# The tile loop of a delta-rule attention: the first tile's state products, the order around its join, the shape of the Grams, and how w2 is loaded

### Which function is being tuned?

```python
# B, H, S, D = 4, 8, 768, 48
k_n = k / (norm(k, axis=-1) + 1e-6)
state = zeros(B, H, D, D)
for t in range(S):
    y[:, :, t] = einsum('bhd,bhde->bhe', q[:, :, t], state)
    v_old = einsum('bhde,bhd->bhe', state, k_n[:, :, t])
    state = state + beta[:, :, t] * einsum('bhd,bhe->bhde', k_n[:, :, t], v[:, :, t] - v_old)
x = y.transpose(0, 2, 1, 3).reshape(3072, 384)
logits = x @ phi                                     # 32 slots
d, c = softmax(logits, axis=0), softmax(logits, axis=1)
slots = (d.T @ x).reshape(8, 4, 384)
slot_out[e] = relu(slots[e] @ w1[e]) @ w2[e]         # w1 (8, 384, 1024), w2 (8, 1024, 384)
x = c @ slot_out
h = x @ w_in                                         # (384, 2048)
out = maximum(0.01 * h, h) @ w_out
```

### What was edited?

1. Tile 0 does without k S and q S: the state is zero there. Its new values are taken from the scaled v itself, and its first output product opens the accumulation.
2. At g = -1 the turns of k and q, the scores and the Grams stand ahead of tile 0's cross terms and join, on TensorE and on ScalarE; at g = 0 the new values stand ahead of tile 1's cross terms. VectorE's mask of the first scores moves to the front of g = -1.
3. A Gram is 16 products of 64x64 (a head and half of the batches each), where it was 8 of 128x128.
4. w2 of the first four experts is loaded by SyncE in 32 pieces of 192 KB, two per tile from tile 1 on, behind the tile's loads of k, q and v.
5. GpSimd scales v at the front of its step and clears the inverse behind its three block products.

```diff
@@ -161,6 +161,8 @@
                 sp.dma_start(ring[part(b), t % depth, :, 0:width], here).then_inc(loaded[t % depth], 16)
+        pieces = [(e, f) for e in range(persistent["first_w2"], persistent["w2_sb"][0].shape[1])
+                  for f in range(persistent["w2_sb"][0].shape[2])]
         for g in range(FIRST - 2, NTILE):
@@ -171,9 +173,16 @@
             if (t := tile(g + 3)) is not None:
-                if t >= RING_V:
-                    sp.wait_ge(resid_ready, t - RING_V + 1)
+                if t == RING_V:
+                    sp.wait_ge(u_full, 1)
+                elif t > RING_V:
+                    sp.wait_ge(resid_ready, t - RING_V)
                 load(v_raw, RING_V, v, t, D, v_loaded)
+            if g >= 1:
+                for i in range(2 * g - 2, min(2 * g, len(pieces))):
+                    e, f = pieces[i]
+                    sp.dma_start(persistent["w2_sb"][0][:, e, f], w2[e].rearrange("(f p) n -> p f n", p=P)[:, f]).then_inc(
+                        persistent["w2_sb_loaded"][0], 16)
         sp.wait_ge(qT_full, NTILE)
@@ -205,13 +214,12 @@
         for g in range(FIRST, NTILE + 1):
-            m = batch_at(g, UNPACK)
-            if m is not None:
-
-                if m:
-                    pool.wait_ge(inv_tok_ready, m)
-                    pool.wait_ge(inv_t_made, m)
-                nc.gpsimd.memset(inv, 0.0).then_inc(inv_clear, 1)
+            if (t := tile(g + 1)) is not None:
+                pool.wait_ge(v_loaded[t % RING_V], 16 * B * (t // RING_V + 1))
+                pool.wait_ge(norm_ready, t // GROUP + 1)
+                own = v_raw[:, t % RING_V]
+                norms = norm_tok[t // GROUP % 2][:].rearrange("p (h a) -> p h a", a=GROUP)[:, :, t % GROUP]
+                nc.gpsimd.tensor_tensor(own, own, norms.unsqueeze(2).to_broadcast([P, H, D]), ALU.mult).then_inc(v_scaled, 1)
             if (t := tile(g + 1)) is not None:
@@ -225,18 +233,17 @@
                 blocks(whole_t[t % 2], slots(inv_t[t // GROUP % 2][:], t), own_batch).then_inc(early_ready, 1)
-                pool.wait_ge(v_loaded[t % RING_V], 16 * B * (t // RING_V + 1))
-                pool.wait_ge(norm_ready, t // GROUP + 1)
-                own = v_raw[:, t % RING_V]
-                norms = norm_tok[t // GROUP % 2][:].rearrange("p (h a) -> p h a", a=GROUP)[:, :, t % GROUP]
-                nc.gpsimd.tensor_tensor(own, own, norms.unsqueeze(2).to_broadcast([P, H, D]), ALU.mult).then_inc(v_scaled, 1)
+            m = batch_at(g, UNPACK)
+            if m is not None:
+
+                if m:
+                    pool.wait_ge(inv_tok_ready, m)
+                    pool.wait_ge(inv_t_made, m)
+                nc.gpsimd.memset(inv, 0.0).then_inc(inv_clear, 1)
             if (t := tile(g - 3)) is not None:
...
                 nc.gpsimd.tensor_copy(logits_tok[:, t, :], x_turn[(t + 1) % 2][:, DM:]).then_inc(logits_kept, 1)
-            if 0 <= g < persistent["w2_sb"][0].shape[1] - persistent["first_w2"]:
-                e = persistent["first_w2"] + g
-                load_expert(pool, persistent["w2_sb"][0][:, e], w2, e, persistent["w2_sb_loaded"][0])
         pool.wait_ge(turn_ready, NTILE)
@@ -273,7 +280,7 @@
             pe.wait_ge(bridge_ready, t + 1)
-            pe.wait_ge(kT_ready, done(g + LEAD + 1))
+            pe.wait_ge(kT_ready, done(g + LEAD + (1 if g >= 0 else 2)))
             for h, c in both:
@@ -282,7 +289,7 @@
             pe.wait_ge(first_ready, t + 1)
-            pe.wait_ge(qT_ready, t + 1)
+            pe.wait_ge(qT_ready, t + 1 if g >= 0 else t + 2)
             for h, c in both:
@@ -290,12 +297,16 @@
         def new_values(g):
-            pe.wait_ge(resid_ready, g + 1)
+            if g:
+                pe.wait_ge(resid_ready, g)
+            else:
+                pe.wait_ge(v_scaled, 1)
             pe.wait_ge(early_ready, g + 1)
             pe.wait_ge(join_ready, g + 1)
+            values = resid[g % 2] if g else v_raw[:, 0]
             for h, c in both:
                 last = nc.tensor.matmul(mixed[half(c), own_heads(h)], whole_t[g % 2][half(c), h].rearrange("p b c -> p (b c)"),
-                                        resid[g % 2][half(c), h, :], start=True, stop=True)
+                                        values[half(c), h, :], start=True, stop=True)
             last.then_inc(u_full, 1)
@@ -311,7 +322,7 @@
                 last = nc.tensor.matmul(kept[half(c), own_heads(h)], m_t[half(c), h, :], u[g % 2][half(c), h, :],
-                                        start=False, stop=True, skip_group_check=True)
+                                        start=(g == 0 and h == 0), stop=True, skip_group_check=True)
             last.then_inc(y_full, 1)
@@ -350,10 +361,11 @@
                 pe.wait_ge(state_ready, 2 * g + 4)
-            for h in range(H):
+            for h, c in both:
                 p, par = divmod(h, 2)
-                own = k_t[par * SECOND:par * SECOND + D, t % RING_T, p, :]
-                last = nc.tensor.matmul(deep[:, gram_banks(t).start + par, p * P:(p + 1) * P], own, own, start=True, stop=True)
+                own = k_t[par * SECOND:par * SECOND + D, t % RING_T, p, half(c)]
+                last = nc.tensor.matmul(deep[half(c), gram_banks(t).start + par, p * SECOND:(p + 1) * SECOND], own, own,
+                                        start=True, stop=True)
             last.then_inc(g_full, 1)
@@ -361,19 +373,24 @@
             last.then_inc(full, 1)
+        def cross_and_values(g):
+            if (t := tile(g + 1)) is not None:
+                cross_terms(g, t)
+            new_values(g)
+
         pe.wait_ge(constants_loaded, 16)
...
         for g in range(FIRST, NTILE):
-            if g == 0:
+            if g == 1:
                 pe.wait_ge(phi_loaded, 16)
-            if g >= 0:
+            if g > 0:
                 old_values(g)
                 old_outputs(g)
-            if (t := tile(g + 1)) is not None:
-                cross_terms(g, t)
-            if g >= 0:
+                cross_and_values(g)
+            elif g == 0:
                 new_values(g)
-            if (t := tile(g + 1)) is not None:
+                cross_terms(g, g + 1)
+            if g >= 0 and (t := tile(g + 1)) is not None:
                 join(g, t)
@@ -383,17 +400,22 @@
                 pe.wait_ge(kT_ready, t)
-                pe.wait_ge(cross_ready, done(g + 2))
+                if g >= 0:
+                    pe.wait_ge(cross_ready, done(g + 2))
                 turn(turned[0], k_raw, t % RING_K, kT_full)
...
                 pe.wait_ge(qT_ready, t)
-                pe.wait_ge(join_ready, done(g + 2))
+                if g >= 0:
+                    pe.wait_ge(join_ready, done(g + 2))
                 turn(turned[1], q_raw, t % RING_Q, qT_full)
...
                 grams(g, t)
+            if g == -1:
+                cross_terms(g, 0)
+                join(g, 0)
         pe.wait_ge(turn_ready, NTILE - 1)
@@ -411,29 +433,42 @@
             nc.scalar.copy(x_turn[t % 2][:, 0:width], mixed[:, 0:width]).then_inc(turn_ready, 1)
+        def keep_cross(t):
+            act.wait_ge(cross_full, t + 1)
+            nc.scalar.copy(cross[:].rearrange("p h c -> p (h c)"), turned[0][:, 0:H * HALF]).then_inc(cross_ready, 1)
+
+        def keep_join(t):
+            act.wait_ge(join_full, t + 1)
+            act.wait_ge(blocks_ready, 4)
+            for b in range(B):
+                last = nc.scalar.copy(whole_t[t % 2][part(b), :, b % 2, HALF:],
+                                      turned[1][part(b), 0:H * HALF].rearrange("p (h c) -> p h c", c=HALF))
+            last.then_inc(join_ready, 1)
+
+        def keep_values(g):
+            act.wait_ge(u_full, g + 1)
+            nc.scalar.copy(u[g % 2][:].rearrange("p h d -> p (h d)"), mixed[:, 0:DM]).then_inc(u_ready, 1)
+
+        def square_roots(m):
+            act.wait_ge(lower_ready, m + 1)
+            if m:
+                act.wait_ge(norm_ready, m)
+            nc.scalar.activation(small[:, 0, :], diagonal(lower), ACT.Sqrt).then_inc(root_ready, 1)
+
         for g in range(FIRST, NTILE):
-            if (t := tile(g + 1)) is not None:
-                act.wait_ge(cross_full, t + 1)
-                nc.scalar.copy(cross[:].rearrange("p h c -> p (h c)"), turned[0][:, 0:H * HALF]).then_inc(cross_ready, 1)
-            if g >= 0:
-                act.wait_ge(u_full, g + 1)
-                nc.scalar.copy(u[g % 2][:].rearrange("p h d -> p (h d)"), mixed[:, 0:DM]).then_inc(u_ready, 1)
-            if (t := tile(g + 1)) is not None:
-                act.wait_ge(join_full, t + 1)
-                act.wait_ge(blocks_ready, 4)
-                for b in range(B):
-                    last = nc.scalar.copy(whole_t[t % 2][part(b), :, b % 2, HALF:],
-                                          turned[1][part(b), 0:H * HALF].rearrange("p (h c) -> p h c", c=HALF))
-                last.then_inc(join_ready, 1)
+            if g == 0:
+                keep_values(g)
+            if g >= 0 and (t := tile(g + 1)) is not None:
```

(33 more changed lines are left out.)

### What does the profiler show before the change?

The page is one execution under the profiler, slowest core; times in us unless marked ns, Lnnn a source line. Parts: engine busy times, 40 slices in busy tenths (PEclk is TensorE's granted clock), DMA queues, the critical chain, the costliest instruction groups (busy, mean ns, idle before and its releaser), DMA issues. The chain is left out here.

```text
span 611.7 us, 20077 instructions
## 1 busy us (share of the span) xinstructions
PE 557.3 (91%) x8543; PEld 498.8 (82%) x8543; DVE 339.0 (55%) x629; ACT 258.4 (42%) x572; POOL 98.2 (16%) x159
## 2 busy tenths in 40 slices
PE   5979889999999999999567885999999999999996
PEld 4769789999999999998323435998989989899896
DVE  0576546757777688443514266555555555555552
ACT  4644343545454533342202053444544544444442
POOL 9022241141323233240000050000000000000000
PEclk9968787999999999999595996999999999999999
DMA  6534766333343223207699920001010010100101
GB/s 106 97 65 123 166 151 142 71 53 67 56 69 65 43 43 52 36 14 277 229 395 338 342 71 1 1 1 53 0 51 0 0 51 0 51 0 0 51 2 51
DMA packets 94268, 51.78 MB, mean 85 GB/s; under 512 B 79856, under 2 KB 89392, under 8 KB 93808
## 3 DMA queue, kind: packets, MB, share of 16 engines
q1 hardware_dynamic: 91664, 44.06, 27.3%
q0 software_dynamic: 1984, 6.39, 3.4%
q10 hardware_dynamic: 544, 0.20, 0.1%
HBM read 45.91 MB, written 4.72 MB: 83 GB/s over the span
## 5 line engine op out<-in xcount | busy, mean ns | idle before, releaser
L941 PE MATMUL out_ps<-w_hi,g_hi 128*128 128x384 f32 x384 | 131.1, 341 | 6.7 <-DVE out_sb L994 4.9
L942 PE MATMUL out_ps<-w_lo,g_hi 128*128 128x384 f32 x384 | 130.5, 340 | 0.0
L943 PE MATMUL out_ps<-w_hi,g_lo 128*128 128x384 f32 x384 | 130.4, 340 | 0.0
L982 DVE TENSOR_TENSOR g_full<-leaked,h_ps 128x512 f32<-128x512 f32 x96 | 66.0, 688 | 100.5 <-ACT leaked L957 100.3
L957 ACT ACTIVATE leaked<-h_ps 128x512 f32<-128x512 f32 x96 | 57.5, 600 | 118.4 <-PE h_ps L930 118.4
L941 PEld LDWEIGHTS out_ps<-w_hi,g_hi 128*128 128x128 f32 x384 | 72.9, 190 | 9.1 <-ACT out_sb L968 5.3
L554 DVE TENSOR_TENSOR state<-state,deep 64x768 f32<-64x768 f32 x48 | 45.7, 952 | 57.1 <-PE deep L306 56.4
L942 PEld LDWEIGHTS out_ps<-w_lo,g_hi 128*128 128x128 f32 x384 | 72.9, 190 | 3.7
L943 PEld LDWEIGHTS out_ps<-w_hi,g_lo 128*128 128x128 f32 x384 | 72.9, 190 | 0.0
L987 DVE TENSOR_TENSOR g_lo<-g_full,g_hi 128x512 fp32r<-128x512 f32 x96 | 65.7, 684 | 0.2
L962 ACT CAST g_hi<-g_full 128x512 fp32r<-128x512 f32 x96 | 58.8, 612 | 0.6 <-DVE g_full L982 0.5
(11 more groups left out here) (121 smaller groups left out, 819.3 us busy)
## 6 DMA issues: line engine op xcount, KB each, us to landing
w<-in_moe_w_dram SPq DMA_DIRECT2D x12, 1536.0 KB, 12.8
w<-in_moe_w_dram POOLq DMA_DIRECT2D x4, 1536.0 KB, 9.2
k_raw<-in_k_dram SPq DMA_DIRECT2D x96, 48.0 KB, 2.3
q_raw<-in_q_dram SPq DMA_DIRECT2D x96, 48.0 KB, 2.2
v_raw<-in_v_dram SPq DMA_DIRECT2D x96, 48.0 KB, 2.3
out_dram<-out_sb SPq DMA_DIRECT2D x24, 192.0 KB, 1.9
w_in_sb<-in_moe_w_in_dram SPq DMA_DIRECT2D x1, 3072.0 KB, 10.1
w_out_sb<-in_moe_w_out_dram SPq DMA_DIRECT2D x4, 768.0 KB, 13.9
```

What stands on the lines that cost most here:

```text
L941: nc.tensor.matmul(out_ps[i][:, 0:DM], hi, w_hi[:, k, :], start=(k == 0), stop=False)
L942: nc.tensor.matmul(out_ps[i][:, 0:DM], hi, w_lo[:, k, :], start=False, stop=False)
L943: last = nc.tensor.matmul(out_ps[i][:, 0:DM], lo, w_hi[:, k, :], start=False, stop=(k == KF - 1))
L982: nc.vector.tensor_tensor(g_full[k % 2][:], leaked[k % 2][:], h_ps[k % SLOTS][:], ALU.max).then_inc(max_done, 1)
```

### How fast was the old version?

| | before |
|---|---|
| time, median of 3 runs | 616.79 us (616.57 to 619.02) |
| profiled execution, time | 613.51 us |
| its span | 611.7 us |
| TensorE busy | 557.3 us, 91% |
| VectorE busy | 339.0 us, 55% |
| ScalarE busy | 258.4 us, 42% |
| GpSimd busy | 98.2 us, 16% |
| TensorE busy and granted clock, 36 to 80 us | 39.84 of 44 us, 0.77 |
| the same, 80 to 100 us | 18.23 of 20 us, 0.74 |
| the same, 100 to 150 us | 50.00 of 50 us, 1.00 |
| share of the DMA engines, 80 to 100 us | 0.88 |
| the same, 100 to 150 us | 0.33 |

### Faster or slower?

The edit saved 2.8% of the run time.

The changed kernel takes 599.18 us (median of 4 runs, 593.78 to 600.96), the kernel before, on the same chip, 616.68 us (613.86 to 619.02): a ratio of 0.9716, 95% interval 0.9654 to 0.9778, 17.5 us less. The profiled execution took 597.43 us, its span is 595.6 us. Some executions of a kernel take over 1.5% longer than its fastest one; the ratios leave those out, which in the experiments are two of the four with w2's large transfers put back (the profiled one among them), one of the four without w2 in the loop, and one of the seven of the kernel before on either chip.

What follows compares the result with a forecast made beforehand. The prediction took TensorE to bound the kernel in the tile loop. From 616.8 us it took 7 (Grams), 11 (w2 pieces) and 8 (first tile), about 591; it predicted 592 us, range 584 to 603.

Steps and rivals of the forecast that it cites:

- two long stops of TensorE: Tile loop: TensorE stops inside product groups in tiles of 15.02 and 16.90 us, 11.4 us more than two undisturbed ones.
- This I had put at 11 us: Tile loop: w2 in 192 KB pieces, two per tile, ends both stops and the slow stretches behind them, saving 11 us.
- late instructions, as I had read them: Both stops, during w2's 1.5 MB transfers, were read as late instruction loading; one waited 2.29 us for "issue", not any semaphore.
- The 64x64 Grams: 7 us expected: Tile loop: Grams in the causal scores' shape take 0.47 us off each of 15 tiles, 7 us.
- comes out whole: Tile loop: TensorE never idles between about 100 and 250 us, so shortening its work there shortens the time fully.
- The first tile: 8 us expected: First cross term to second tile's k S: 20.5 us becomes some 12, without k S and q S and with reordered work.
- less where the clock stays low: First tile: condition that the 8 us saving shrinks where TensorE's clock stays low; the first cross term ran at half clock.
- The way that I named to the other side: Pieces share k, q, v's queue; two stops stay, four more come at 5.7 us each: 625 us; chance of slower 0.03.

### Why the prediction held, and which of its terms did not

I forecast 592 us, within 584 to 603; 599.18 was measured. The direction and the main cause were right; one of three terms came to almost nothing, and a second was smaller and had other reasons.

**The main cause: w2 in 32 pieces of 192 KB instead of four transfers of 1.5 MB ended two long stops of TensorE.** This I had put at 11 us. With that part of the change alone, on the kernel before, the time fell from 617.5 to 607.4 us (ratio 0.9868, 0.9778 to 0.9957), and 14 tiles that had taken 154.5 us took 142.8. With the large transfers put back into the changed kernel, tiles of 17.08 and 15.81 us returned, and the ratio to the kernel before went from 0.9716 (0.9654 to 0.9778) to 0.9853 (0.9761 to 0.9946). The stops are late instructions, as I had read them: all 63 pauses of TensorE of over 0.3 us inside a group of products, in all kernels between 50 and 250 us, ended 1.2 to 1.6 us after a 16 KB load of instructions had landed. Ahead of the two long ones 8.1 and 7.6 us lay between such landings, where it was 3.5 to 6.4 in the same kernel between 100 and 275 us. In which way w2's large transfers hold the loads up was not tried.

**The 64x64 Grams: 7 us expected, 0.4 measured in the tiles and nothing net in the time. This is the step that failed.** I took 0.47 us per tile off and held that, because TensorE was never idle (it was for 0.4 us between 100 and 250 us), what shortens its work "comes out whole". The price of the work was even better, 0.62 us per tile. But with the 128x128 Grams put back and everything else of the change kept, the kernel took 599.15 us, against 599.18. TensorE with the wide Grams runs 10.24 us per tile without a pause; with the narrow ones 9.6 us where undisturbed, but 10.1 on average, so tiles 1 to 14 took 141.85 us against 142.26. With 0.62 us off each of the 14 it would have been 133.6. Of the 8.3 us between, some 7 are the 14 pauses of over 0.3 us in these tiles, each ended by a landed load.

The narrow Grams need 305 pairs of weight load and product per tile where there were 289, in less time. Some 125 pairs were counted between two landings, which with the 11 waits of a tile is an estimate of 256 instructions to a load of 16 KB. By it a load lasts 9.61 * 256 / 621 = 3.96 us, where it lasted 10.24 * 256 / 589 = 4.45. They landed 4.24 us apart on average between 60 and 190 us. That spacing also follows from how fast TensorE uses them, so it is the pauses, not the spacing, that tell that loads came late. A kernel with the wide Grams and 64 more short pairs per tile, which by the same working also asked for a load every 4.0 us, had such pauses too. So the limit of the loop had two names: TensorE's work, and just under it the supply of its instructions, which no row of the profile lists as busy.

The rate of use alone does not settle when a load is late. From tile 15 on, where no Grams are made, every kernel runs 269 pairs in 8.71 us where undisturbed, a load per 4.1 us, and in 64 such tiles of the eight kernels only 7 pauses came. And with the narrow Grams and no w2 in the loop at all, the pauses in tiles 1 to 14 came to 3.2 us, where the pieces were beside them to 7.5 and 6.8, in one execution each. So what else the DMA engines carry may matter too; that was not tried apart.

One more stretch bears on the account. The changed kernel (us; busy us and instructions of TensorE, its weight loads, VectorE, ScalarE, GpSimd; granted clock; DMA share, GB/s):

```profile
215.00:235.40 20.40, 20.04 (x613) 18.87 (x612) 14.67 (x25) 7.37 (x21) 7.73 (x14) 1.00 0.29 52
235.40:245.60 10.20, 10.20 (x173) 9.28 (x169) 3.15 (x4) 2.50 (x7) 0.61 (x1) 0.50 0.02 4
245.60:262.00 16.40, 16.40 (x495) 15.36 (x495) 5.28 (x7) 6.54 (x18) 6.18 (x12) 1.00 0.08 16
```

At 235.4 us the granted clock fell to 0.50, 1.2 of 2.4 GHz, for 10.2 us; the last pause of TensorE before it, 0.37 us, had ended at 234.04. The Trainium skill, "TensorE: Matmul & The Clock Gate", section "What's actually happening", knows only these two levels; the trace agrees, 0.50 and 1.00. The 12.55 us tile is this; it and the one behind it cost 5.1 us more than two undisturbed tiles of 8.71 us, and make most of the 5.85 us that tiles 15 to 22 lost. But these tiles make no Grams, and with the pieces alone and the wide Grams the clock fell for as long at 213.6 us, behind a wait of 0.4 us for VectorE. So this loss is not shown to belong to the narrow Grams, nor to the pauses: others as long had no such result, and without w2 in the loop the clock fell once, at 120.3 us, with nothing longer than the 0.31 us between weight loads of an undisturbed tile in the 12 us before. What brings the clock down stays open.

**The first tile: 8 us expected, 5.4 measured at the start of the second tile, and for other reasons than I gave.** I counted on k S and q S falling away and on TensorE working while VectorE finishes the inverse. With the wide Grams kept, the new order moved the second tile's start from 57.4 only to 55.3 us. Without the new order, the narrow Grams alone had it at 51.7 us, so that with them the new order moved it by nothing (52.2): they let VectorE begin on the first group at 17.7 instead of 21.2 us. I had reckoned 12 us from the first cross term to the second tile, at full clock; it took 18.0, of which 16.9 at half clock. My condition, "less where the clock stays low", applied: the granted clock from 36 to 58 us was 0.66, where the kernel before had 0.69. The time itself gives the new order 8.2 us (607.4 us with the pieces alone, 599.2 us with the pieces and the new order, on two chips), of which the traces show 2.1 at the start and 3.9 in a low clock later that one of the two executions had and the other not. So how much of it belongs to the new order stays open.

**The sum.** Added one after the other, pieces, new order and narrow Grams come to about -10, -8 and 0 us in time. The last two do not simply add, since both shorten the stretch ahead of the second tile: with the old order the narrow Grams moved that start by 5.7 us and the time from 607.4 to 604.2 us. Two differences, mostly of the clock, nearly cancelled in the profiled execution, and that is luck: the 5.85 us lost in tiles 15 to 22, and the 3.9 us by which the part from the last tile on is shorter. This last goes with stretches of low clock there (10.2 + 13.7 + 10.2 us of it, against 17.1 + 13.7 + 10.2 before); the change touches nothing there but the count in one wait, and four other kernels of the study had 329.5 to 329.8 us there, like the kernel before (329.4). My sum without the Grams' 7 us would have been 598 us, so the forecast held because its range was wide enough to lose one term. The way that I named to the other side, pieces that share the queue of k, q and v, so that the two long stops stay and more come, did not come about: with the pieces and the wide Grams no tile from 2 to 14 was disturbed, though beside the narrow Grams the pauses were more with the pieces than without.

### What carries over to other kernels?

An engine that is never idle may still not be the only limit, and work taken off it may not come off the time: where many short products follow each other, look at the instruction queue, and at stops "for issue" in the middle of a group of equal instructions. Fewer, longer instructions can be worth as much as less work; halving the time of a group by doubling its instructions may give nothing. Large weight transfers that nobody waits for belong in small pieces when they run beside such a stretch.

### What did the runs show of the hardware that I had not expected?

- TensorE's instructions come in loads of 16 KB during the run, 64 of them in the changed kernel, 125 or so pairs of weight load and product each. The five kernels with the denser streams got them 4.2 to 4.6 us apart on average (60 to 190 us, their stretches of low clock included), though at full clock they would by my estimate have used one up every 4.0 us, and had pauses; the kernel with the wide Grams, the new order and w2 in pieces, at 4.45 us, had none. It is no hard ceiling: with the narrow Grams and w2's large transfers done, one kernel ran four tiles in a row at 9.61 to 9.62 us before it stopped.
- A pause ends 1.2 to 1.6 us after the load has landed, not at the landing (63 of 63).
- With no w2 in the loop at all and the narrow Grams, the granted clock still fell three times to 0.50, and tiles of 13.8 to 14.3 us came of it; TensorE's pauses of 0.3 us and more were 8 in that execution, and one of the three falls, at 120.3 us, had none in the 12 us before it. Seven pauses in the first 14 tiles go with three falls there, 14 in the changed kernel's with none. What brings the clock down stays open.
